# Attention's fp32 products in 64-row by 32-column tiles, with packed rows computed per head

## The diff under test

`scores_p`, `scores_q` and `packed_w` take a head's operands from one half of the partitions (64 rows) and two halves of the output alternate between the row halves, with `q`, `k` and `moe_w_in` laid out on the host to suit. `pT` and `packedT` hold every head on both halves. `packed_rows` now makes the packed rows (not transposed), one product of 32 columns for each head and block of 96 keys; VectorE scales them by 1/sum and writes them twice side by side, and one transpose (`tr_packed`) turns both copies. ScalarE's scaling of the second scores, `own_block`, and the factor in `round_pw` and `lo_pw` are gone, and VectorE's 32x32 transpose reads the second scores in PSUM.

```diff
             def scores_p(G):
...
-                for s in range(2):
-                    for h in range(QH):
+                for h in range(QH):
+                    for s in range(2):
                         rows = slice(h * NP, (h + 1) * NP)
-                        last = nc.tensor.matmul(at(G)[rows, s * 512:s * 512 + HT], pT[:, r, rows],
-                                                kT[:, r, h // 2, s * HT:(s + 1) * HT], start=True, stop=True)
+                        dims = head_dims(h, s)
+                        last = nc.tensor.matmul(at(G)[rows, s * 512:s * 512 + HT], pT[dims, r, rows],
+                                                kT[dims, r, h // 2, s * HT:(s + 1) * HT], start=True, stop=True)
...
+            def head_dims(h, other):
+
+                half = (h + other) % 2
+                return slice(half * D, (half + 1) * D)
...
             def packed_rows(G):
...
-                for i in range(2):
-                    cols = slice(i * 2 * NP, (i + 1) * 2 * NP)
-                    for j in range(KJ):
-                        last = nc.tensor.matmul(at(G)[:, cols],
-                                                v_nat[:, r, j, 2 * i:2 * i + 2, :].rearrange("p h d -> p (h d)"),
-                                                a1T[:, j, cols], start=j == 0, stop=j == KJ - 1)
-                last.then_inc(packedT_ps_done, 1)
+                for j in range(KJ):
+                    for h in range(QH):
+                        rows = slice(h * NP, (h + 1) * NP)
+                        last = nc.tensor.matmul(at(G)[rows, 0:D], a1T[:, j, rows], v_nat[:, r, j, h, :],
+                                                start=j == 0, stop=j == KJ - 1)
+                last.then_inc(packed_ps_done, 1)
+
+            def tr_packed(G):
+                pe.wait_ge(packed_ready, G + 1)
+                nc.tensor.transpose(at(G)[:, 512:512 + P], packed[:, :, :].rearrange("p a d -> p (a d)"), ident[:, :]
+                                    ).then_inc(packedT_ps_done, 1)
 
             def scores_q(G):
...
-                        pe.wait_ge(s2s_ready, G)
-                for s in range(2):
-                    for h in range(QH):
+                        pe.wait_ge(t2_ready, G)
+                for h in range(QH):
+                    for s in range(2):
                         rows = slice(h * NP, (h + 1) * NP)
-                        last = nc.tensor.matmul(at(G)[rows, s * 512:s * 512 + HT], packedT[:, r, rows],
-                                                qT[:, r, h // 2, s * HT:(s + 1) * HT], start=True, stop=True)
+                        dims = head_dims(h, s)
+                        last = nc.tensor.matmul(at(G)[rows, s * 512:s * 512 + HT], packedT[dims, r, rows],
+                                                qT[dims, r, h // 2, s * HT:(s + 1) * HT], start=True, stop=True)
...
             def packed_w(b, n):
...
-                for r in range(NR):
-                    for h in range(QH):
+                for h in range(QH):
+                    for r in range(NR):
                         rows = slice(h * NP, (h + 1) * NP)
-                        last = nc.tensor.matmul(at_ps[rows, r * FW:(r + 1) * FW], packedT[:, r, rows],
-                                                w_in_raw[:, m % 2, 2 * r + h // 2, :], start=True, stop=True)
-                    last.then_inc(pw_done, 1)
+                        dims = head_dims(h, r)
+                        last = nc.tensor.matmul(at_ps[rows, r * FW:(r + 1) * FW], packedT[dims, r, rows],
+                                                w_in_raw[dims, m % 2, 2 * r + h // 2, :], start=True, stop=True)
+                        if h == QH - 1:
+                            last.then_inc(pw_done, 1)
 
             def attention_first():
...
                 tr_a1(1)
+                tr_packed(0)
                 packed_rows(1)
                 scores_q(0)
+                tr_packed(1)
                 scores_q(1)
...
+            def attention_even_late(b, c):
+                if b + 1 < B and (c == 6 or c == 11):
+                    tr_packed(NR * (b + 1) + (c - 6) // 5)
...
                     up1(T, c)
+                    if T == 0:
+                        attention_tile0_late(c)
+                    elif T % 2 == 0:
+                        attention_even_late(T // 2, c)
...
-            def scale_s2(G):
...
                 for r in range(NR):
                     act.wait_ge(pw_done, NR * (b * NF + n) + r + 1)
-                    nc.scalar.activation(up_hi[n // 2][:, n % 2 * NR + r, :], at_ps[:, r * FW:(r + 1) * FW],
-                                         ACT.Copy, scale=rinv1[b % 2 * NR + r]).then_inc(pw_hi_ready, 1)
+                    nc.scalar.copy(up_hi[n // 2][:, n % 2 * NR + r, :], at_ps[:, r * FW:(r + 1) * FW]).then_inc(pw_hi_ready, 1)
...
+            def drain_packed(G):
+                dve.wait_ge(packed_ps_done, G + 1)
+                dve.wait_ge(rinv1_ready, G + 1)
+                if G >= 1:
+                    dve.wait_ge(packedT_ps_done, G)
+                nc.vector.tensor_scalar(packed[:, :, :], at(G)[:, 0:D].unsqueeze(1).broadcast_to([P, 2, D]), rinv1[G % NR],
+                                        None, ALU.mult).then_inc(packed_ready, 1)
+
             def drain_packedT(G):
                 dve.wait_ge(packedT_ps_done, G + 1)
-                nc.vector.tensor_tensor(packedT[:, G % NR, :], at(G)[:, 0:P], own_block[:, :],
-                                        ALU.mult).then_inc(packedT_ready, 1)
+                nc.vector.tensor_copy(packedT[:, G % NR, :], at(G)[:, 512:512 + P]).then_inc(packedT_ready, 1)
 
             def transpose_s2(G):
                 r = G % NR
-                dve.wait_ge(s2s_ready, G + 1)
-                nc.vector.transpose(t2[:, r].rearrange("p t n -> p (t n)"), s2s[:, r, :]).then_inc(t2_ready, 1)
+                dve.wait_ge(s2_done, G + 1)
+                nc.vector.transpose(t2[:, r].rearrange("p (a t) n -> p a (t n)", a=2), halves(at(G))[:, :, 0:HT]
+                                    ).then_inc(t2_ready, 1)
```

More of the change, by code:

```diff
@@ L70, in mlp_attention_kernel @@
             a1T = sb(ctx, "a1T", [KEYS, KJ, P])
+            packed = sb(ctx, "packed", [P, 2, D])
             packedT = sb(ctx, "packedT", [P, NR, P])
-            s2s = sb(ctx, "s2s", [P, NR, S])
+            a2 = sb(ctx, "a2", [P, NR, S])
             t2 = sb(ctx, "t2", [P, NR, NB, 32])
             ident = sb(ctx, "ident", [P, P])
[L75 to L79, removed]
+            stats = sb(ctx, "stats", [P, 5 * NR + 2 * NR * NB])
+        max1, nbias1, sum1, sume1, rinv1 = ([stats[:, i * NR + r:i * NR + r + 1] for r in range(NR)] for i in range(5))
+        max2, sum2 = ([stats[:, 5 * NR + (i * NR + r) * NB:5 * NR + (i * NR + r + 1) * NB] for r in range(NR)]
                       for i in range(2))
@@ L114, in at @@
             return at_first if G == 1 else at_ps
-        zeroed, ident_zero, ident_ready = sem("zeroed"), sem("ident_zero"), sem("ident_ready")
+        ident_zero, ident_ready = sem("ident_zero"), sem("ident_ready")
         k_in, q_in, v_in, p_in = ([sem(f"{n}_in{r}") for r in range(NR)] for n in "kqvp")
@@ L121, in mlp_attention_kernel @@
         a1T_ps_done, a1T_ready = sem("a1T_ps_done"), sem("a1T_ready")
+        packed_ps_done, packed_ready = sem("packed_ps_done"), sem("packed_ready")
         packedT_ps_done, packedT_ready = sem("packedT_ps_done"), sem("packedT_ready")
-        s2_done, s2s_ready, t2_ready = sem("s2_done"), sem("s2s_ready"), sem("t2_ready")
+        s2_done, t2_ready = sem("s2_done"), sem("t2_ready")
         max2_ready, sub2_ready, exp2_ready = sem("max2_ready"), sem("sub2_ready"), sem("exp2_ready")
@@ L187, in load_v @@
                 if b >= 1:
-                    sp.wait_ge(packedT_ps_done, 2 * (b - 1) + r + 1)
+                    sp.wait_ge(packed_ps_done, 2 * (b - 1) + r + 1)
                 sp.dma_start(v_nat[:, r].rearrange("p j h d -> p (j h d)"), v[b, r]).then_inc(v_in[r], 16)
@@ L235, in load_x @@
                              x_layer1.rearrange("(c p) n -> p c n", p=P)[:, :, t * TN:(t + 1) * TN]).then_inc(x_in[T % 2], 16)
-            sp.wait_ge(zeroed, 1 + QH)
             load_kp(0, 0)
@@ L372, in packed_w @@
                     pe.wait_ge(packedT_ready, NR * (b + 1))
-                    pe.wait_ge(s2s_ready, NR * (b + 1))
+                    pe.wait_ge(t2_ready, NR * (b + 1))
                 else:
@@ L404, in attention_tile0, with attention_tile0_late @@
                     packed_rows(NR + (c - 10) // 4)
+            def attention_tile0_late(c):
+                if c == 10 or c == 14:
+                    tr_packed(NR + (c - 10) // 4)
             def attention_even(b, c):
@@ L447, in down1 @@
                 if T == 0 and c == 0:
-                    pe.wait_ge(s2s_ready, NR)
+                    pe.wait_ge(t2_ready, NR)
                 pe.wait_ge(g_lo_ready, n + 1)
@@ L550, in round_a2 @@
                 act.wait_ge(a2_ready, G + 1)
```

(54 more changed lines are left out.)

## What the kernel has to compute

```python
def sm_attn(qq, kk, vv):
    s = scale * np.matmul(qq, kk.transpose(0, 1, 3, 2))
    a = np.exp(s - np.max(s, axis=-1, keepdims=True))
    a = a / (np.sum(a, axis=-1, keepdims=True) + 1e-09)
    return np.matmul(a, vv)
# q, k, v: (8 batches, 8 heads, 576, 64); p: (8, 8, 32, 64)
p_packed = sm_attn(p, k, v)
out = sm_attn(q, p_packed, p_packed)
x = out.transpose(0, 2, 1, 3).reshape(4608, 512)
h = x @ moe_w_in                              # 512 x 2048
g = h * np.tanh(softplus(h))
x = g @ moe_w_out                             # 2048 x 512
h = x @ moe2_w_in
y = (h - np.tanh(h)) @ moe2_w_out
```

## Baseline

| | before |
|---|---|
| three runs, median (lowest to highest) | 1596.86 us (1594.68 to 1597.09) |
| the profiled execution, its own time | 1598.0 us |
| its span | 1596.2 us |
| PE, PEld busy | 1568.1 us (98%), 1347.9 us (84%) |
| DVE, ACT busy | 518.5 us (32%), 582.2 us (36%) |
| the chain that ended last | PE 97%, DVE 1%, ACT 1%, DMA 1% |
| share of L380, L347, L364, L329 in that chain | 4%, 3%, 1%, 1% |
| mean granted clock of TensorE | 0.989 |

### Profiler output for the unedited kernel

How to read it: one execution, slowest core, us unless ns; L and a number is a source line. 1 busy time by engine, 2 the same in 40 slices (tenths; PEclk the granted TensorE clock), 3 DMA queues, 4 the chain that set the end, 5 groups by cost and what they waited for, 6 DMA issues and landing times.

```text
span 1596.2 us, 22589 instructions
## 1 busy us (share of the span) xinstructions
PE 1568.1 (98%) x9568; PEld 1347.9 (84%) x9568; DVE 518.5 (32%) x913; ACT 582.2 (36%) x1113; POOL 47.5 (3%) x42
## 2 busy tenths in 40 slices
PE   5899999999999999999999999999999999999999
PEld 3688989989898898989988888888888888888887
DVE  3534243342423334244442222222222222222222
ACT  1645455454545445455531212222222212222212
POOL 0000000000000000000011000000101010000000
PEclk7899999999999999999999999999999999999999
DMA  5553223232323223022420101010000101010000
GB/s 175 184 197 110 75 99 116 87 111 62 109 93 105 93 88 105 17 69 95 138 77 1 53 1 53 0 41 13 27 27 0 53 1 53 1 53 0 27 1 27
DMA packets 57524, 105.26 MB, mean 66 GB/s; under 512 B 3664, under 2 KB 18000, under 8 KB 57424
## 3 DMA queue, kind: packets, MB, share of 16 engines
q1 hardware_dynamic: 57424, 103.82, 19.6%
HBM read 84.93 MB, written 18.87 MB: 65 GB/s over the span
## 4 chain that ended last, share of the span: by engine, by line
PE 97%; DVE 1%; ACT 1%; DMA 1%; issue 0%; SPq 0%; ACTq 0%
PE y_ps L457 8%; PE y_ps L456 8%; PE y_ps L455 8%; PE h_ps L476 8%; PE h_ps L477 8%; PE y_ps L491 8%; PE y_ps L490 8%; PE h_ps L478 8%; PE y_ps L492 8%; PE h_ps L438 5%; PE h_ps L440 4%; PE h_ps L439 4%; PE at_ps L380 4%; PE at_ps L347 3%; PE at_ps L364 1%; PE at_ps L329 1%
## 5 line engine op out<-in xcount | busy, mean ns | idle before, releaser
L596 ACT ACTIVATE t_h<-h_ps 128x512 f32<-128x512 f32 x144 | 86.1, 598 | 599.5 <-PE h_ps L478 599.5
L457 PE MATMUL y_ps<-g_hi,w_out_lo 128*128 128x288 f32 x1024 | 302.0, 295 | 0.0
L456 PE MATMUL y_ps<-g_lo,w_out_hi 128*128 128x288 f32 x1024 | 301.5, 294 | 0.0
L455 PE MATMUL y_ps<-g_hi,w_out_hi 128*128 128x288 f32 x1024 | 301.1, 294 | 0.0
L775 DVE TENSOR_TENSOR g_lo<-g_all,g_hi 128x512 fp32r<-128x512 f32 x144 | 99.7, 693 | 557.8 <-ACT g_hi L601 557.8
L766 DVE TENSOR_TENSOR g_lo<-g_all,g_hi 128x288 fp32r<-128x288 f32 x256 | 117.8, 460 | 391.9 <-ACT g_hi L592 391.3
L476 PE MATMUL h_ps<-up_hi,w_in_hi 128*128 128x512 f32 x576 | 224.1, 389 | 0.0
L478 PE MATMUL h_ps<-up_hi,w_in_lo 128*128 128x512 f32 x576 | 224.1, 389 | 0.0
L477 PE MATMUL h_ps<-up_lo,w_in_hi 128*128 128x512 f32 x576 | 224.1, 389 | 0.0
L490 PE MATMUL y_ps<-w_out_hi,g_hi 128*128 128x512 f32 x576 | 224.1, 389 | 0.0
L491 PE MATMUL y_ps<-w_out_hi,g_lo 128*128 128x512 f32 x576 | 224.1, 389 | 0.0
(11 more groups left out here) (76 smaller groups left out, 1669.9 us busy)
## 6 DMA issues: line engine op xcount, KB each, us to landing
w_in_raw<-in_moe_w_in SPq DMA_DIRECT2D x32, 1024.0 KB, 5.0
kT<-in_k SPq DMA_DIRECT2D x16, 576.0 KB, 4.0
v_nat<-in_v SPq DMA_DIRECT2D x16, 576.0 KB, 4.4
qT<-in_q SPq DMA_DIRECT2D x16, 576.0 KB, 4.0
x_layer<-y_sb SPq DMA_DIRECT2D x64, 144.0 KB, 1.9
up_lo<-x_layer SPq DMA_DIRECT2D x9, 1024.0 KB, 5.1
out_y<-y_sb SPq DMA_DIRECT2D x36, 256.0 KB, 2.7
w_raw<-in_moe_w_out SPq DMA_DIRECT2D x16, 512.0 KB, 3.8
```

The source lines that it names most:

```text
L455: nc.tensor.matmul(y_ps[j][:, 0:HT], w_out_hi[:, c, js], gh, start=c == 0, stop=False)
L456: nc.tensor.matmul(y_ps[j][:, 0:HT], w_out_hi[:, c, js], gl, start=False, stop=False)
L457: last = nc.tensor.matmul(y_ps[j][:, 0:HT], w_out_lo[:, c, js], gh, start=False, stop=c == FC - 1)
```

## Timing with the edit

New time over old: 0.9532, so faster.

The changed kernel takes 1521.14 us (median; 1520.78 to 1521.75) against 1596.96 us: a ratio of 0.9532, with a 95% interval of 0.952 to 0.9544.

The account below looks back on a forecast made before the run. TensorE, with 97% of the chain of waits, was taken to bound the kernel. Batches -49, tile 0 -3.5 and the first batch -6 us made -58; 4 us taken back left -54 us, so 1543 us, range 1528 to 1576 us.

Parts of the forecast that it names:

- seven batches, each: Each later batch: packed_w -3.4, score products -1.9, packed_rows -2.4, added transpose +0.7, in sum -7.0 us.
- tile 0 beside them: In tile 0, three packed_w products get shorter, giving -3.5 us.
- the start, to the first `up1`: First batch, where packed_rows took 5.36 us and the scaling of s2 leaves the chain: -6 us.
- taken back for draining and issue: Over the whole sum, 4 us returned for draining when the tile shape changes and for issue: -58 becomes -54 us.
- The saving of the row halves: Sixteen records need two rounds, not four: packed_w falls by about 0.85 us, a score product by 0.48 us.
- what is left without them: If the row halves only run in turn, packed_rows and the start still give some 12 us, 1585 us.
- the term that was mis-sized in the batches: packed_rows, from 24 records to 48 of 32 columns in four tiles: 2.63 to 1.4 us, -2.4 us a batch.
- The added transpose: Beside six transposes that take 0.82 us in all, it costs 0.35 us with its resuming, +0.7 us a batch.
- the new drain hides behind `up1`: VectorE's new drain hides behind the six products of up1; no cost was put on it.
- The expected gain of ScalarE's scaling leaving the chain: In the first batch the scaling of s2 leaves the chain; part of the -6 us there, not sized alone.

## Looking back

### Why the prediction was wrong: right way and main mechanism, several terms mis-sized

The main cause of the measured 75.8 us is that TensorE, which holds 97% of the chain, now works in up to eight small tiles side by side for the score products and `packed_w`, and in four for `packed_rows`. With these two kinds of product put back on 128 rows and all else kept, the kernel took 1559.3 us: the row halves give 38.2 us, 36.6 of them in seven batches at 5.23 us. That is rather too little, as TensorE got to its faster pace sooner at the start of that execution. The remaining 37.4 us came together with `packed_rows` per head: 21.8 us in the seven batches, the rest in the start and in tile 0, where one fall of the clock is missing. How much of that rest the change causes isn't shown.

The prediction said 1543 us, with 1528 us as the lowest time. Its terms beside what the two profiled executions show (before minus after, 77.1 us of span):

| term | predicted | measured |
|---|---|---|
| seven batches, each | 7.0 us | 8.3 us |
| seven batches in all | 49 us | 58.3 us |
| tile 0 beside them (measured: what remains of the sum) | 3.5 us | 7.2 us |
| the start, to the first `up1` | 6 us | 11.6 us |
| taken back for draining and issue | 4 us | 2.1 us, already in the batches |
| sum (the prediction rounded 54.5) | 54 us | 77.1 us |

- **The saving of the row halves was right.** It was forecast as 0.85 us for `packed_w` and 0.48 us for a score product; it is 0.83 us (1.85 to 1.02) and 0.46 us (1.11 to 0.65). When both halves of a head's output read the same row half, still in 64x32 tiles, `packed_w` took 1.87 us and the kernel 1562.8 us. So it is the eight tiles side by side, and not the shape. This agrees with the Trainium skill, TensorEngine Tiling (Array Packing), under Tiling Modes, which says that tiles work independently and that different ones can load weights and multiply in parallel. The prediction put what is left without them at some 12 us; that kernel was still about 34 us faster than before, so the prediction sized everything else too small.
- **packed_rows was the term that was mis-sized in the batches.** The prediction had 1.4 us for it, without working it out, and -2.4 us a batch; it took 0.81 us, and gave -3.3 us with the longer resuming taken off, which is about 6.5 us of the miss over seven batches. In this order the 48 records take 0.81 / 48 = 17 ns each, against 2.63 / 24 = 110 ns before. The prediction named the four tiles but didn't size what they give: successive products to different column tiles overlap. With the two loops swapped, so that six products of a head follow each other in one tile, the same work took 2.22 us and the kernel 1546.7 us.
- **The transpose was priced from the wrong neighbour.** The added transpose was put at 0.35 us, from an insertion of six transposes (0.82 us) and a step on resuming. It shows no such step: the product behind it came 0.12 us late. For seven batches of two transposes that is 3.2 us of the miss.
- **That the new drain hides behind `up1` was right.** The transpose follows the last product of `up1` after 0.14 us, with no wait.
- **Taking back 4 us for draining and issue was about twice too much.** The step on resuming behind `packed_w` and the scores is 0.33 us in both kernels, the same as from 32-column tiles of 128 rows. Only behind `packed_rows`, which used 128 columns before and now uses 32, it went from 0.18 to 0.33 us. That is 2.1 us for the 14 calls in seven batches, and the measured 8.3 us a batch has it in it.
- **The start was 6 us in the forecast and is 11.6 us in the profile.** By the two chains it divides as follows: the operands of the second group of heads landed 4.1 us sooner (13.54 to 9.40 us), its score product took 0.9 us less (2.15 to 1.21), the two `packed_rows` 1.6 us (3.12 to 1.51) and 3.9 us less (5.36 to 1.51), and the first `scores_q` 1.0 us less. The forecast had the shorter products but only in part, and nothing for the landing. Of the landing about 1 us belongs to the change: with the wait ahead of the first load put back the changed kernel took 1522.2 against 1521.0 us, and the kernel before without its wait 1595.4 against 1596.7 us. The other 3 us are tied to no part of the change: the changed program itself had this product at 9.40 us once and at 11.87 us once. Of the kernel before there is one profile, so its usual landing stays open. So does the pace: in the changed kernel `packed_rows` took 1.51 us twice here instead of its later 0.81 us, while with the score products and `packed_w` on 128 rows it took 0.88 us twice. The expected gain of ScalarE's scaling leaving the chain was mostly eaten. Before, the transpose of these scores started 0.79 us behind `scores_q`; now VectorE first finishes the drain of the second group, and its transpose starts at 20.59 us, 0.66 us behind.
- **Tile 0 held a term that wasn't in the forecast: a fall of the clock.** Its three `packed_w` gave 3.3 us, about as forecast. Beyond them the kernel before lost about 3.4 us; some 0.5 us of the 7.2 are not accounted for. The table of stretches before (from:to us, length, busy us of PE, PEld, DVE, ACT and POOL, granted clock, DMA share, GB/s):

```profile
92.00:96.00 4.00, 2.51 (x22) 2.31 (x20) 2.67 (x5) 0.78 (x3) 0.00 (x0) 0.98 0.66 192
96.00:100.00 4.00, 4.00 (x19) 4.00 (x19) 0.29 (x1) 0.12 (x1) 0.00 (x0) 0.50 0.19 48
100.00:104.00 4.00, 4.00 (x23) 4.00 (x22) 0.46 (x1) 1.14 (x3) 0.00 (x0) 0.67 0.34 100
```

  and after, at the same place of the program:

```profile
72.00:76.00 4.00, 2.88 (x23) 2.64 (x21) 2.33 (x3) 2.79 (x6) 0.00 (x0) 1.00 1.09 364
76.00:80.00 4.00, 3.64 (x69) 3.58 (x70) 1.90 (x7) 0.84 (x2) 0.00 (x0) 1.00 1.04 289
```

  Both have a gap in PE ahead, waiting for the drain of the transposed scores. Before, the clock then granted 0.50, the 1.2 GHz level, while PE was busy without a break: (0.02 + 0.50 + 0.33) times 4 us are 3.4 us lost, and the second `packed_rows` of this tile took 3.99 instead of 2.63 us. After, it stayed at 1.00, the 2.4 GHz level. This repeated: both profiled kernels with the old `packed_rows` fell once in tile 0 (the one without the wait at the start at 76 to 84 us, where its first `packed_rows` took 3.46 us and its second 2.86), and none of the five kernels with the new one did. What in the activity ahead decides it stays open; no run took it apart, and that the shorter `packed_rows` is the cause is only argued.

What of the 37.4 us belongs to which part was not run apart either. With the score products and `packed_w` on 128 rows the trace has a batch of 92.96 us (317.81 - 224.85), 3.1 us under before, so seven batches make 21.8 us, and the start and tile 0 the other 15.6 us.

### What to carry to other kernels

Small products should be counted in rounds of tiles that work at the same time, with successive products going to different tiles: the same 24 products took 0.81 us in turn over four column tiles and 2.22 us head by head. A product that reads zeros to fill 128 rows can be halved if the other 64 rows get work of their own; 64 rows without it gain nothing (1.87 against 1.85 us). And a single profile of a start that waits for loads can be off by 2 to 3 us: take it twice before a term of the sum is read from it.

### What the runs showed of the hardware that was not expected

- **Row halves share a bank at full speed.** In `packed_w` heads 0 and 1 write the same 512 columns of `at_ps`, each into its own 32 partitions, from different row halves. Four rounds over four tiles took 1.85 us, which gives about 0.43 us a round (an estimate). The 16 records end within 1.02 us, which leaves time for two rounds, so all eight tiles and with them both halves were at work on each bank. The Trainium skill, TensorEngine Tiling (Array Packing), under Restrictions and Gotchas, says that different row tiles cannot access the same PSUM bank simultaneously. The measurement differs for outputs in different partitions, and it decides here.
- **The clock column can be blind at the start.** In the changed kernel the first products follow each other by 0.24 us, the pace of the 1.2 GHz level, while the stretch shows a granted clock of 1.00. Its timeline and its table of stretches:

```profile
33.90 0.44 PE L461 MATMUL h_ps<-a_lo,up_hi 128*128 128x288 f32 x1
34.14 0.44 PE L462 MATMUL h_ps<-a_hi,up_lo 128*128 128x288 f32 x1
```

```profile
32.00:36.00 4.00, 2.50 (x14) 1.68 (x22) 2.62 (x4) 3.28 (x5) 0.00 (x0) 1.00 0.17 12
```

  The changed kernel with the old start has the same spacing of 0.24 us in the same stretch, and there the column says so:

```profile
32.00:36.00 4.00, 2.84 (x22) 1.69 (x22) 2.38 (x4) 3.28 (x6) 0.00 (x0) 0.50 0.05 11
```

  The column also shows 1.00 while `packed_rows` took 1.51 us at the start of the changed kernel and 0.88 us in the kernel with 128-row score products. So near a start the spacing of equal products is the surer sign, and mean granted clocks of 0.996 and 1.0 need not mean different speeds.
